# Where the products over 128 rows stand in the loop of a chunked delta-rule attention

**Profile.** How to read it: one execution, slowest core, us unless ns; L and a number is a source line. 1 busy time by engine, 2 the same in 40 slices (tenths; PEclk the granted TensorE clock), 3 DMA queues, 4 the chain that set the end, 5 groups by cost and what they waited for, 6 DMA issues and landing times.

```text
span 1006.0 us, 30279 instructions
## 1 busy us (share of the span) xinstructions
PE 963.0 (96%) x12809; PEld 892.4 (89%) x12809; DVE 658.5 (65%) x1583; ACT 439.7 (44%) x1010; POOL 528.0 (52%) x656
## 2 busy tenths in 40 slices
PE   7899999999998589999999999999999999999997
PEld 3698888898997479999999999999999999999997
DVE  6978777787776687786777657748657758732000
ACT  4455555554554044263263353344335335326322
POOL 3335555464651075385385376467458449439533
PEclk9989989898999589999999999999999999999999
DMA  4233333232210040310300300310130040030000
GB/s 138 74 93 91 109 84 109 77 92 57 62 41 22 22 134 1 127 32 17 126 24 24 127 24 24 107 43 25 49 102 24 2 149 19 7 134 24 17 1 24
DMA packets 37575, 61.84 MB, mean 61 GB/s; under 512 B 4800, under 2 KB 26688, under 8 KB 37440
## 3 DMA queue, kind: packets, MB, share of 16 engines
q1 hardware_dynamic: 34368, 50.46, 16.0%
q0 software_dynamic: 3072, 9.44, 2.9%
HBM read 50.44 MB, written 9.44 MB: 60 GB/s over the span
## 4 chain that ended last, share of the span: by engine, by line
PE 62%; POOL 2%; DVE 2%; issue 1%; DMA 0%; ACT 0%; POOLq 0%; DVEq 0%
PE PS L1609 60%; POOL xgT L1242 1%; PE PS L1588 1%; PE PS L1575 1%; PE PS L1627 1%; POOL act_t L1242 0%; PE PS L1558 0%; POOL w_lo L1246 0%; DMA xg<-x_rows,idx 0%; POOL xg L1253 0%; DVE over L1424 0%; PE PS L1594 0%; DVE hits L1435 0%; POOLq L1099 0%; DVE cand L1453 0%
## 5 line engine op out<-in xcount | busy, mean ns | idle before, releaser
L1242 POOL TENSOR_TENSOR act_t<-whole,act_t 128x384 fp32r<-128x384 f32 x192 | 198.7, 1038 | 246.8 <-ACT whole L1317 246.0
L1311 ACT ACTIVATE act_t<-PS 128x384 fp32r<-128x384 f32 x192 | 94.5, 492 | 344.9 <-PE PS L1609 344.9
L1609 PE MATMUL PS<-w_out_hi,act_t 128*128 128x384 f32 x768 | 220.7, 342 | 0.5 <-POOL act_t L1242 0.5
L1609 PE MATMUL PS<-x2T,w_in_hi 128*128 128x384 f32 x768 | 218.1, 341 | 0.0
L1609 PEld LDWEIGHTS PS<-x2T,w_in_hi 128*128 128x128 f32 x768 | 140.8, 188 | 0.8 <-ACT x2T L1309 0.4
L1609 PEld LDWEIGHTS PS<-w_out_hi,act_t 128*128 128x128 f32 x768 | 139.2, 188 | 1.0 <-POOL act_t L1242 0.8
L1609 PE MATMUL PS<-x2T,w_in_lo 128*128 128x384 f32 x384 | 130.6, 340 | 0.0
L1609 PE MATMUL PS<-w_out_lo,act_t 128*128 128x384 f32 x384 | 130.6, 340 | 0.0
L1609 PE MATMUL PS<-xgT,w_hi 128*128 128x384 f32 x384 | 108.3, 341 | 2.4 <-POOL xgT L1242 1.8
L1609 PE MATMUL PS<-act_t,w_hi 128*128 128x384 f32 x384 | 105.6, 335 | 0.0
L1317 ACT ACTIVATE whole<-PS 128x384 f32<-128x384 f32 x192 | 93.6, 487 | 0.0
(11 more groups left out here) (244 smaller groups left out, 1878.6 us busy)
## 6 DMA issues: line engine op xcount, KB each, us to landing
w_sb<-moe_w SPq DMA_DIRECT2D x16, 768.0 KB, 5.5
w_sb<-moe_w SPq DMA_DIRECT2D x32, 384.0 KB, 7.7
k_in<-k_t SPq DMA_DIRECT2D x24, 192.0 KB, 2.8
KQ<-q_t SPq DMA_DIRECT2D x48, 96.0 KB, 2.2
v_in<-v_t SPq DMA_DIRECT2D x24, 192.0 KB, 2.6
x_rows<-ysb SPq DMA_DIRECT2D x48, 96.0 KB, 2.3
w_out<-moe_w_out SPq DMA_DIRECT2D x16, 192.0 KB, 2.5
w_in<-moe_w_in SPq DMA_DIRECT2D x14, 192.0 KB, 2.9
```

Source lines behind the costliest of these rows:

```text
L1242: nc.gpsimd.tensor_tensor(lo, whole_of(t), hi.bitcast(F32), ALU.subtract).then_inc(rest_ok, 1)
L1311: nc.scalar.activation(hi, src, func).then_inc(hi_ok, 1)
L1609: ins = mm(o, a, b, start=start, stop=stop, skip_group_check=True)
```

**Starting point.**

| what | value |
|---|---|
| time, median of 3 executions | 1003.06 us (997.28 to 1011.1) |
| the profiled execution: its time, and the span of its records | 1007.77 us, 1006.0 us |
| TensorE (PE) busy over the span | 963.0 us, 96% |
| DVE, POOL, ACT busy over the span | 658.5 us, 528.0 us, 439.7 us |
| PE busy from 160 to 210 us (inside the attention) | 47.33 of 50 us |
| granted TensorE clock from 160 to 210 us; over the whole span | 0.93; 0.965 |

**Task.**

```python
# q, k, v: (4, 8, 768, 48)   beta: (4, 8, 768)
for t in range(S):
    kt, vt, bt = (k_n[:, :, t], v[:, :, t], beta[:, :, t, None])
    y[:, :, t] = np.einsum('bhd,bhde->bhe', q[:, :, t], state)
    v_old = np.einsum('bhde,bhd->bhe', state, kt)
    state = state + bt[:, :, :, None] * np.einsum('bhd,bhe->bhde', kt, vt - v_old)
...
x = attn_out.transpose(0, 2, 1, 3).reshape(B * S, H * D)
logits = x @ w_gate                      # 3072 x 384 times 384 x 8
...                                      # routing, experts, feed-forward
```

**Change tried.** In a step of the PE's loop, `turn_x` and `turn_k` now follow `from_state` directly, and `gate` and `read_state` stand around `to_state`. The turned outputs move from bank 2 to bank 7, the logits from bank 7 to bank 4, and the waits and ScalarE's order are adapted.

```diff
@@ ScalarE: copies out of PSUM, and their order in a step
-                copy(xT[:, :, :], PS[:, 2, 0:DM].rearrange("p (k t) -> p k t", t=C)).then_inc(xT_sb, 1)
+                copy(xT[:, :, :], PS[:, 7, 0:DM].rearrange("p (k t) -> p k t", t=C)).then_inc(xT_sb, 1)
...
-                    copy(logits[CH * (c % 2):CH * (c % 2) + CH, m, :], PS[rows(b), 7, DM:DM + E]).then_inc(lg_sb, 1)
+                    copy(logits[CH * (c % 2):CH * (c % 2) + CH, m, :], PS[rows(b), 4, DM:DM + E]).then_inc(lg_sb, 1)
...
                     take_x(n, 0)
+                if live(n - 1):
+                    take_xt(n - 1)
                 if live(n + 1):
                     take_l4(n + 1)
...
-                if live(n - 1):
-                    take_xt(n - 1)
                 if live(n):
                     take_x(n, 1)
                 if live(n + 1):
                     round_b(n + 1)
-                if live(n - 1):
-                    take_logits(n - 1)
...
                     take_y(n)
+                if live(n - 1):
+                    take_logits(n - 1)
                 if live(n + 2):
                     take_l2(n + 2)
@@ TensorE: waits and banks
             def prod24(n):
                 pe.wait_ge(P8_sb, n + 1)
-                if n >= 2:
-                    pe.wait_ge(xT_sb, n - 1)
...
             def solve_hi(n):
                 pe.wait_ge(P32_sb, n + 1)
                 pe.wait_ge(bhi_sb, n + 1)
+                if n >= 2:
+                    pe.wait_ge(lg_sb, 2 * (n - 1))
...
             def apply(n):
                 pe.wait_ge(X_sb, 2 * n + 1)
                 pe.wait_ge(H_ok, n + 1)
-                if n == 1:
-                    pe.wait_ge(S_sb, 2)
+                if n:
+                    pe.wait_ge(xT_sb, n)
...
             def to_state(n):
                 pe.wait_ge(X_sb, 2 * n + 2)
                 pe.wait_ge(B_sb, n + 2)
-                if n:
-                    pe.wait_ge(lg_sb, 2 * n)
...
             def turn_x(n):
                 pe.wait_ge(Y_sb, n + 1)
-                if n + 2 < NT:
-                    pe.wait_ge(L8_sb, n + 3)
                 for k in range(KD):
-                    last = nc.tensor.transpose(PS[:, 2, k * C:k * C + C], ysb[n % 2][:, k * C:k * C + C], identf[:, :])
+                    last = nc.tensor.transpose(PS[:, 7, k * C:k * C + C], ysb[n % 2][:, k * C:k * C + C], identf[:, :])
...
-                    last = mm(PS[:, 7, DM:DM + E], xT[:, k, :], wg_sb[:, k, :], start=(k == 0), stop=(k == KD - 1))
+                    last = mm(PS[:, 4, DM:DM + E], xT[:, k, :], wg_sb[:, k, :], start=(k == 0), stop=(k == KD - 1))
@@ TensorE: the order of a step
                     from_state(n + 1)
+                if live(n - 1):
+                    turn_x(n - 1)
+                if live(n + 3):
+                    turn_k(n + 3)
                 if live(n + 1):
                     beside_p(n + 1)
                     level4(n + 1)
-                if live(n + 3):
-                    turn_k(n + 3)
...
-                if live(n - 1):
-                    turn_x(n - 1)
                 tail(n, 3)
                 if live(n):
                     correct_hi(n)
...
                     correct_lo(n)
-                if live(n - 1):
-                    gate(n - 1)
...
                     prod32(n + 1)
+                if live(n - 1):
+                    gate(n - 1)
                 if 0 <= n < NT - 2:
                     to_state(n)
+                if n >= 1 and live(n + 1):
+                    read_state(n + 1)
                 if n == -2:
                     fill(5)
                 if live(n + 2):
                     square_l(n + 2)
-                if n >= 1 and live(n + 1):
-                    read_state(n + 1)
-                if live(n + 2):
                     square_lt(n + 2)
```

More of the change, by code:

```diff
@@ L715, in _ @@
             c = (NT - 1) // 2
-            nc.vector.tensor_copy(logits[CH * (c % 2):CH * (c % 2) + CH, NT - 1, :], PS[rows(1), 7, DM:DM + E]).then_inc(lg_sb, 1)
+            nc.vector.tensor_copy(logits[CH * (c % 2):CH * (c % 2) + CH, NT - 1, :], PS[rows(1), 4, DM:DM + E]).then_inc(lg_sb, 1)
         @block.tensor
```

**Effect.** New time over old: 1.019, so slower.

| | before | after |
|---|---|---|
| time, median | 1005.57 us (4 executions, 997.28 to 1011.1) | 1023.92 us (4 executions, 1021.28 to 1026.58) |
| ratio after to before | | 1.019, 95% interval 1.011 to 1.027 |
| the profiled execution: time, span | 1007.77 us, 1006.0 us | 1024.51 us, 1022.4 us |
| mean granted TensorE clock of that execution | 0.965 | 0.965 |
| first product of the routing, behind the attention | 329.5 us | 345.9 us |

The account below looks back on a forecast made before the run. The matrix engine's own order was taken to set the attention step, about 11.5 us. Waits added less shape changes saved gave 13 us over 21 steps, half-clock stretches 10 us more: 1026 us, range 990 to 1070.

Parts of the forecast that it names:

- Prod24 would wait: In each attention step, with the gate gone, prod24 waits for DVE's sum behind prod8: at least 0.55, up to 1.0 us.
- the correction that comes later: The correction ahead of prod24 comes later against DVE's sum, raising prod24's wait from at least 0.55 to up to 1.0 us.
- Level8 would wait: With turn_k gone from between level4 and level8, only apply covers ACT's copy of the turned keys: 0.3 to 0.4 us of waiting.
- Both waits together: The waits of level8 for ACT and prod24 for DVE, together 0.9 to 1.4 us added per attention step.
- The changes of shape saved: Fewer changes of array shape around the five moved groups: 0.5 to 0.8 us less per step, some 15 us in all.
- a step would grow by about 0.6 us: Added waits against saved changes of shape in each attention step: about 0.6 us more, 13 us over 21 steps.
- Three more stretches at half clock: In the attention, longer waits in every step bring a few more half-clock stretches: three at 3.5 us, 10 us.
- Its mechanism: In the attention, moved groups had covered two copies, by ACT and DVE; without them the matrix engine waits, 0.9 to 1.4 us per step.
- The strongest way to the other side: DVE and ACT reach their copies earlier, waits vanish, only saved shape changes remain: about 988 us; no separate chance given.

**Why the prediction was right, and where its errors cancelled.**

The kernel became slower because a product that was moved had filled the time in which PE otherwise waits for DVE. Behind prod8, DVE must add its result to a sum, and the next product of the chain, prod24, reads that sum. The gate's product used to stand between the two and held PE 0.76 us; with it gone prod24 waits 0.77 us in every step. With the gate alone put back into the changed kernel the time fell from 1023.92 to 1012.84 us, the ratio to the kernel before from 1.019 to 1.0063, and the step from 12.54 to 11.78 us, where it had been 11.50 us. The second part is the turn of the keys. Level8, another product of the chain, writes to the bank that the turned keys leave by a copy on ACT, and ACT makes that copy behind the copy of level4's result. The turn and apply used to stand between level4 and level8 and cover both copies; with apply alone left there, level8 waits 0.31 us. With the turn of the keys alone put back the step was 12.32 us and the time 1019.39 us; with both put back the step was 11.55 us and the time 1006.61 us, a ratio of 1.0016 (0.9982 to 1.0049), which is no measurable loss.

Point by point, the prediction (1026 us, from the profile before) said:

- Prod24 would wait 0.55 to 1.0 us in each step. It waits 0.77 us. The lower figure was the end of DVE's sum less the start of the gate; for the rest the prediction named the correction that comes later. With the gate alone moved, the wait is 0.54 us, the lower figure. The rest is there only in the runs in which the turn of the outputs too had left its place ahead of the corrections (and the state's read its own; no run parts these two): DVE, with other work ahead of the sum in its order, then begins the sum 0.36 us after prod8's end, where it had been 0.04 us. So the turn of the outputs was probably a third cover, which the prediction did not count.
- Level8 would wait 0.3 to 0.4 us for the copy of the keys. It waits 0.31 us.
- Both waits together would cost 0.9 to 1.4 us a step. By the starts of the groups around them they cost 1.31 us, 0.86 us at prod24 and 0.45 us at level8, a little more than the idle time that the profile marks.
- The changes of shape saved would be worth 0.5 to 0.8 us a step. This term was too large: the starts of the groups give about 0.1 us each for turn_x, level4 and square_l, 0.06 us for turn_k and 0.03 us for the second square, 0.37 us in all. The mistake was to take neighbours that contract over 128 rows for neighbours of one shape. The turns use 128 columns, the reads from the state 64, and the state's update has 64 rows. From_state held PE 0.81 us before the 64x64 group that followed it in the kernel before, and 0.82 us before the turn of the outputs in the kernel after; the gate held it 0.76 us before a 64x64 group and 0.77 us before the state's update. Of the groups brought together only the two turns share a shape. What became cheaper are these two, now side by side, level4, which a turn no longer follows, and the two squares, between which the state's read had stood. The Trainium skill, in TensorEngine Tiling (Array Packing), Key Properties, says that a change of the tiling mode, not just of the tile, drains the engine. The trace is in line with it: by those 0.81 and 0.82 us one change of shape cost as much as another.
- So a step would grow by about 0.6 us (the middles of its two ranges give 0.5), 13 us over 21 steps. A step at full clock grew by 1.04 us, which would make 22 us, and yet the 21 steps took only 13.4 us more.
- Three more stretches at half clock would add 10 us. From 45 to 310 us the granted clock of the two profiled executions is the same, 0.95. Between the last update of the state and the routing it is 0.78 against 0.90, an estimated 3.8 us. Whether this belongs to the change is not shown: the four executions of the kernel after had a mean clock of 0.963 to 0.967, but 25 executions of the kernel before ranged from 0.960 to 0.978 (median 0.972), and no run was made for it.
- Not foreseen was a wait that goes. In the kernel before, prod32 waited for DVE in four of the steps, 4.3 us in all, because DVE was held up behind a square root that stood on ACT behind the copy of the logits. The change moves that copy behind the root, and these waits are gone. With that order of ACT alone, in the kernel before, the time fell from 1004.03 to 997.82 us.

In the profiled executions the 16.4 us are 13.4 us in the steps and 3.9 us behind them, less 0.9 us ahead of them. Of the 22 us that the longer step should have cost, the wait given back takes 4.3 us. Some 4 us more are missing; idle time of PE for which the profile shows no releaser fell from 3.4 us in the kernel before to 0.7 us (40 to 315 us), and the rest stays open. The forecast had 13 us from the steps and 10 us from the clock. Its mechanism and both waits were right. That its 13 us for the steps met the 13.4 measured was luck: it took too much off for the changes of shape, and it did not know of the wait that goes and of the idle time that vanished. The clock term was more than twice the 3.8 us that can be put down to the clock in these two executions, and these lie behind the full steps for which it was meant.

The strongest way to the other side had been that the copies come earlier and the waits vanish, for 988 us. They did not: against the products that they follow the copies came later, the sum after prod8 by 0.32 us, and ACT began to copy the keys 1.34 us after their turn had ended, where it had been 0.04 us.

**What to carry to other kernels.**

Before moving a product to stand with its like, look at what it covers: the distance between the producer's end and the end of the copy behind it is a wait as soon as the filler is gone, and here the move of the gate, which held PE 0.76 us before and 0.77 us after, saved nothing and opened a wait of 0.77 us. How long the wait becomes depends on the other engine's order as well: it was 0.54 us as long as another product stood a little further ahead. What counts as alike is the whole shape of the array's use, rows and columns, and the starts of consecutive groups show what a boundary costs. When a change also reorders a copy engine, look at what stood behind the moved copy: here a root for DVE that ran in every fourth step did, and freeing it alone was worth 0.7%.

**What the runs showed of the hardware that was not expected.**

In the kernel before, three of the four waits of prod32 for DVE, those of 1.13 to 1.17 us, ended with the clock already at half: the prod32 behind such a wait took 0.63 or 0.64 us instead of 0.44, and the state's update 2.02 us instead of 1.14. The fourth, of 0.79 us, was followed by full speed. The fourth, which came first in time, and one of the three:

```profile
80.40 0.44 PE L756 MATMUL PS<-P,L 64*64 64x64 f16 x16 [0.79 <-DVE P L622]
...
182.49 0.64 PE L756 MATMUL PS<-P,L 64*64 64x64 f16 x16 [1.17 <-DVE P L622]
```

With those waits taken away the clock was 1.00 from 45 to 310 us in the profiled execution, the fastest of 12, and the median over the 12 was 0.9795 for the whole span (0.977 to 0.986), against 0.971 for 17 executions of the kernel before (0.967 to 0.980). The gain of 6.2 us (4.6 to 9.5) is thus likely more than the 4.3 us of the waits themselves. They are not the only road to half clock: a stretch of the kernel before, from 51 us, has no such wait ahead of it, and the changed kernel, without those waits but with 0.31 and 0.77 us in each step, has such stretches about as often, five from 45 to 315 us in its profiled execution against four before. What sets them off there stays open; no run was made for it.
